# Feed-forward stage: token chunks of 384, 512, 512, 512 and 384 in place of six of 384

## The edit

The first and the last chunk keep 384 tokens, the three between take 512, so there are 60 steps in place of 72. Four output banks are in use, the second value bank moves to another bank, and there are four output tiles in SBUF. The buffers of tokens and activations grow; routing tables move into the same arena, and the expert stage's tiles are put in another order there. The norm of the last expert block is spread over steps 9, 10 and 11 of the first chunk and step 2 of the second. The first chunk and the last but one are now written out, and the loop runs over the two between.

```diff
-CHUNK = 3 * P
-NCH = N // CHUNK
+CHUNK, EDGE = 4 * P, 3 * P
+NCH = 2 + (N - 2 * EDGE) // CHUNK
...
-    def __init__(self, sem, sb):
+    def __init__(self, sem, arena, sb):
         self.sem = sem
-        self.part = sb("r_part", [P, B, 5, 2 * E])
-        self.fold = sb("r_fold", [P, P])
-        self.below = sb("r_below", [P, P])
+        place = arena.run(arena.CONSTS)
+        self.part = place("r_part", [P, B, 5, 2 * E])
+        self.fold = place("r_fold", [P, P])
+        self.below = place("r_below", [P, P])
+        self.rank_i, self.rank = place("r_rank_i", [P, NT, E], i32), place("r_rank", [P, NT, E])
+        self.col_i, self.col = place("r_col_i", [P, P], i32), place("r_col", [P, P])
...
         place = arena.run(arena.LATE)
+        self.y, self.sq = place("e_y", [P, KD, BT]), place("e_sq", [P, KD, BT])
+        self.pre, self.inv = place("e_pre", [P, BT]), place("e_inv", [P, BT])
         self.xhi, self.xlo = (place(n, [P, 2, KD, BT], f32r) for n in ("e_xhi", "e_xlo"))
         self.hhi, self.hlo = (place(n, [P, 3, BT], f32r) for n in ("e_hhi", "e_hlo"))
-        self.y, self.sq = place("e_y", [P, KD, BT]), place("e_sq", [P, KD, BT])
-        self.pre, self.inv = place("e_pre", [P, BT]), place("e_inv", [P, BT])
...
-    TPC = CHUNK // P
+    XSIDE, XLOW, ACTS, OUTS = 5952, 2048, 195840, 174080
     ORDER = [(w, j) for j in range(NPC) for w in "gvo"]
     DUE = {1: (4,), 2: (6,), 3: (7,), 4: (5,), 5: (8,), 6: (9,), 7: (10,), 9: (11,)}
     PREP, EARLY = 10, 4
-    LAST_SQUARES, LAST_SUM, LAST_ROOT = 2, 3, 4
+    LAST_SQUARES, LAST_SUM, LAST_ROOT, LAST_NORM = 9, 10, 11, 2
...
-        self.g_ps, self.v_ps = [banks.h[0][:, :], banks.x[0][:, :]], [banks.h[1][:, :], banks.y[:, 3, :]]
-        self.o_ps = [banks.y[:, t, :] for t in range(self.TPC)]
+        self.g_ps, self.v_ps = [banks.h[0][:, :], banks.x[0][:, :]], [banks.h[1][:, :], banks.x[1][:, :]]
+        self.o_ps = [banks.y[:, t, :] for t in range(CHUNK // P)]
+        self.last_ps = banks.y[:, 3, :]
+
+    def width(self, c, k=0):
+        c = c + k // KFF
+        return EDGE if isinstance(c, int) and c in (0, NCH - 1) else CHUNK
+
+    def begin(self, c):
+        return 0 if isinstance(c, int) and c == 0 else c * CHUNK - (CHUNK - EDGE)
+
+    def tiles(self, c):
+        return self.width(c) // P
...
     def each_inner(self, e, step):
-        step(0, 0, False)
-        step(0, 1, False)
-        with e.Fori(0, NCH - 1) as c:
+        for k in range(KFF + 2):
+            step(0, k, 2 <= k < KFF)
+        with e.Fori(1, NCH - 2) as c:
             for k in range(2, KFF + 2):
                 step(c, k, k < KFF)
+        for k in range(2, KFF + 2):
+            step(NCH - 2, k, k < KFF)
         for k in range(2, KFF):
             step(NCH - 1, k, False)
...
-            e.activation(self.eg[:, k % 2, :], self.g_ps[k % 2][:, 0:CHUNK], ACT.Exp, scale=-1.0).then_inc(self.s_e, 1)
+            w = self.width(c, k)
+            e.activation(self.eg[:, k % 2, 0:w], self.g_ps[k % 2][:, 0:w], ACT.Exp, scale=-1.0).then_inc(self.s_e, 1)
...
-            self.last(c, k, e, self.LAST_SQUARES, lambda: ex.squares_fold(e, used))
-            self.last(c, k, e, self.LAST_ROOT, last_norm)
+            self.last(c, k, self.LAST_SQUARES, lambda: ex.squares_fold(e, used))
+            if k == self.LAST_NORM and not isinstance(c, int):
+                with e.If(c == 1):
+                    last_norm()
...
-                        mm = e.matmul(acc[:, 0:CHUNK], a, b, start=(q == 0 and i == 0), stop=(q == KD - 1 and i == 2))
+                        mm = e.matmul(acc[:, 0:width], a, b, start=(q == 0 and i == 0), stop=(q == KD - 1 and i == 2))
...
-            for t in range(self.TPC):
+            for t in range(self.tiles(c)):
                 mm = outer_tile(f, t)
             mm.then_inc(self.s_b, 1)
...
-            self.last(c, k, e, self.LAST_SUM, lambda: ex.squares_sum(e, used))
+            self.last(c, k, self.LAST_SUM, lambda: ex.squares_sum(e, used, self.last_ps))
+            if isinstance(c, int) and c == 0 and k == KFF + 1:
+                e.wait_ge(ex.s_rt, sem.at(ex.s_rt, used))
+                sem.apart(e, used)
```

More of the change, by code:

```diff
@@ L763 @@
 class Arena:
-    SLAB, HALF_SLAB, RAW, XIN, XPAR, LATE, BYTES = 0, 65536, 131072, 147456, 155648, 167936, 204800
+    SLAB, HALF_SLAB, RAW, XIN, XPAR, LATE, CONSTS, BYTES = 0, 65536, 131072, 147456, 155648, 167936, 204800, 209408
     PT, FRONT = 0, 120448
@@ L799 @@
 class Routing:
-    def __init__(self, sem, sb):
+    def __init__(self, sem, arena, sb):
         self.sem = sem
-        self.part = sb("r_part", [P, B, 5, 2 * E])
-        self.fold = sb("r_fold", [P, P])
-        self.below = sb("r_below", [P, P])
+        place = arena.run(arena.CONSTS)
[4 more added lines that the diff above has]
+        self.col_i, self.col = place("r_col_i", [P, P], i32), place("r_col", [P, P])
         self.ones = sb("r_ones", [P, P])
         self.eps = sb("r_eps", [P, 1])
-        self.rank_i, self.rank = sb("r_rank_i", [P, NT, E], i32), sb("r_rank", [P, NT, E])
-        self.col_i, self.col = sb("r_col_i", [P, P], i32), sb("r_col", [P, P])
         self.tok_i, self.tok = sb("r_tok_i", [P, NT], i32), sb("r_tok", [P, NT])
@@ L1304, in step @@
                     with e.If(i > 0):
-                        self.squares_sum(e, i)
+                        self.squares_sum(e, i, banks.x[1])
             outer(i, 6)
@@ L1309, in tensor, with squares_sum, root @@
         return used
-    def squares_sum(self, e, n):
+    def squares_sum(self, e, n, bank):
         e.wait_ge(self.s_pre, self.sem.at(self.s_pre, n))
-        e.matmul(self.banks.x[1][:, 0:BT], self.rt.ones[:, :], self.pre[:, :], start=True, stop=True).then_inc(self.s_ss, 1)
-    def root(self, e, n):
+        e.matmul(bank[:, 0:BT], self.rt.ones[:, :], self.pre[:, :], start=True, stop=True).then_inc(self.s_ss, 1)
+    def root(self, e, n, bank):
         e.wait_ge(self.s_ss, self.sem.at(self.s_ss, n))
         e.wait_ge(self.s_ys, self.sem.at(self.s_ys, n - 1))
-        e.activation(self.inv[:, :], self.banks.x[1][:, 0:BT], ACT.Sqrt, bias=self.rt.eps[:, 0:1], scale=1.0 / DM)\
+        e.activation(self.inv[:, :], bank[:, 0:BT], ACT.Sqrt, bias=self.rt.eps[:, 0:1], scale=1.0 / DM)\
             .then_inc(self.s_rt, 1)
@@ L1374, in step @@
                     with e.If(i > 0):
-                        self.root(e, i)
+                        self.root(e, i, self.banks.x[1])
                     early(e, i, u)
@@ L1489, in __init__ @@
         self.eg = arena.at("f_eg", [P, 2, CHUNK], arena.HALF_SLAB + 5 * 12288)
-        self.x = arena.at("f_x", [P, 2, 2, KD * CHUNK], arena.XPAR, f32r)
-        self.x_raw = arena.at("f_x_raw", [P, 2, 2, KD * CHUNK], arena.XPAR)
-        place = arena.run(arena.LATE + 12288)
+        self.x = arena.at("f_x", [P, 2, self.XSIDE], arena.XPAR, f32r)
+        self.x_raw = arena.at("f_x_raw", [P, 2, self.XSIDE], arena.XPAR)
+        place = arena.run(self.ACTS)
         self.ahi, self.alo = (place(n, [P, 3, CHUNK], f32r) for n in ("f_ahi", "f_alo"))
-        self.ob = [arena.at(f"f_ob{t}", [P, DM], arena.SLAB + 61440 + 2048 * t) for t in range(2)] + [place("f_ob2", [P, DM])]
+        self.ob = [arena.at(f"f_ob{t}", [P, DM], (arena.SLAB + 61440 if t < 2 else self.OUTS - 4096) + 2048 * t) for t in range(4)]
         self.cols = sb("f_cols", [P, NT], i32)
@@ L1502, in __init__, with tile0 @@
             sem.loop("f_t" + n) for n in ("g", "v", "e", "c", "a", "al", "lo", "b", "o", "st"))
-        self.g_ps, self.v_ps = [banks.h[0][:, :], banks.x[0][:, :]], [banks.h[1][:, :], banks.y[:, 3, :]]
-        self.o_ps = [banks.y[:, t, :] for t in range(self.TPC)]
+        self.g_ps, self.v_ps = [banks.h[0][:, :], banks.x[0][:, :]], [banks.h[1][:, :], banks.x[1][:, :]]
[8 more added lines that the diff above has]
+        return self.width(c) // P
+    def tile0(self, c):
+        return 0 if isinstance(c, int) and c == 0 else c * (CHUNK // P) - (CHUNK - EDGE) // P
     def load(self, e, n):
@@ L1527, in load_x @@
     def load_x(self, e, c):
-        e.dma_start(self.x_raw[:, c % 2, 1, :].rearrange("p (k t) -> p k t", k=KD),
-                    self.xn[:, :, c * CHUNK:(c + 1) * CHUNK]).then_inc(self.s_x if c else self.s_x0, 16)
+        e.dma_start(self.x_of(c)[2].rearrange("p (k t) -> p k t", k=KD),
+                    self.xn[:, :, self.begin(c):self.begin(c) + self.width(c)]).then_inc(self.s_x if c else self.s_x0, 16)
     def which(self, w, j):
@@ L1547, in x_of @@
         par = slice(c % 2, c % 2 + 1) if isinstance(c, int) else bass.ds(c % 2, 1)
-        return [x[:, par, low, :].rearrange("p a s -> p (a s)") for x, low in ((self.x, 0), (self.x, 1), (self.x_raw, 1))]
+        n, low = KD * self.width(c), KD * EDGE if isinstance(c, int) and c == 0 else self.XLOW
+        return [x[:, par, a:a + n].rearrange("p a s -> p (a s)") for x, a in ((self.x, 0), (self.x, low), (self.x_raw, low))]
     def x_hi(self, e, c, make):
@@ L1560, in first_x_hi @@
```

(71 more changed lines are left out.)

## The computation

```python
def _moe2_ref(x, w_gate, w_val, w_out, rms_g):   # x: 2304 x 512, d_ff = 1536
    rms = np.sqrt(np.mean(x * x, axis=-1, keepdims=True) + 1e-06)
    xn = x / rms * rms_g
    g = xn @ w_gate
    silu = g * (1.0 / (1.0 + np.exp(-g)))
    val = xn @ w_val
    return (silu * val @ w_out).astype(np.float32)
```

## Where the time went without the edit

| | before |
|---|---|
| time, median of 3 runs | 1037.62 us (1036.63 to 1037.95) |
| the profiled execution: its own time | 1045.15 us |
| the profiled execution: span | 1043.3 us |
| TensorE busy | 995.9 us (95%) |
| TensorE weight loads | 902.3 us (86%) |
| VectorE busy | 783.9 us (75%) |
| ScalarE busy | 424.5 us (41%) |
| GpSimd busy | 202.1 us (19%) |
| VectorE reciprocals of the feed-forward (L1708) | 183.3 us, 72 of 2546 ns |

### Profiler output for the unedited kernel

The page is one execution under the profiler, slowest core; times in us unless marked ns, Lnnn a source line. Parts: engine busy times, 40 slices in busy tenths (PEclk is TensorE's granted clock), DMA queues, the critical chain, the costliest instruction groups (busy, mean ns, idle before and its releaser), DMA issues.

```text
span 1043.3 us, 28839 instructions
## 1 busy us (share of the span) xinstructions
PE 995.9 (95%) x10409; PEld 902.3 (86%) x10410; DVE 783.9 (75%) x1256; ACT 424.5 (41%) x848; POOL 202.1 (19%) x193
## 2 busy tenths in 40 slices
PE   5877999999988999999999999999999999999997
PEld 2356888878878999999999999999999999999996
DVE  8996899999958367656473699787777677777675
ACT  7974666666634255444352442221111221211211
POOL 1035555565403122212120000010100100100101
PEclk9988999999998999999999999999999999999999
DMA  3983757667427725515121610020100000000000
GB/s 142 305 299 131 255 187 250 225 202 267 146 46 238 258 65 197 213 50 214 53 83 50 241 55 1 1 73 11 60 0 27 33 0 30 30 0 0 31 1 31
DMA packets 67080, 117.33 MB, mean 112 GB/s; under 512 B 27137, under 2 KB 38449, under 8 KB 64993
## 3 DMA queue, kind: packets, MB, share of 16 engines
q1 hardware_dynamic: 63008, 103.45, 29.3%
q0 software_dynamic: 4032, 13.37, 3.9%
HBM read 91.41 MB, written 25.40 MB: 112 GB/s over the span
## 4 chain that ended last, share of the span: by engine, by line
PE 66%; DVE 2%; POOL 1%; issue 1%; DMA 0%; ACT 0%; POOLq 0%; DVEq 0%
PE psum L1753 28%; PE psum L1761 14%; PE psum L1266 11%; PE psum L1275 11%; PE psum L1252 1%; DVE f_eg L1708 0%; PE psum L1314 0%; DMA e_xin<-x_tokens,e_col 0%; PE psum L914 0%; POOL e_xin L1218 0%; POOL e_col L1214 0%; PE psum L1258 0%; PE psum L896 0%; DVE f_alo L1696 0%; ACT f_ahi L1668 0%
## 5 line engine op out<-in xcount | busy, mean ns | idle before, releaser
L1708 DVE RECIPROCAL f_eg<-f_eg 128x384 f32<-128x384 f32 x72 | 183.3, 2546 | 0.0
L1676 ACT ACTIVATE f_eg<-psum 128x384 f32<-128x384 f32 x72 | 35.5, 492 | 312.0 <-PE psum L1753 312.0
L1753 PE MATMUL psum<-f_x,f_ghi 128*128 (+1 forms) x576 | 147.5, 337 | 0.4 <-DVE f_x L1569 0.4
L1753 PE MATMUL psum<-f_x,f_vhi 128*128 (+1 forms) x576 | 146.1, 334 | 0.0
L695 ACT ACTIVATE a_pr<-a_sc,a_nmax 128x576 f32<-128x576 f32 x144 | 111.0, 771 | 61.8 <-DVE a_nmax L634 61.4
L634 DVE CUSTOM_DVE_ANT_0 a_sc<-psum,a_bias 128x576 f32<-128x576 f32 x144 | 104.5, 748 | 28.3 <-PE psum L462 27.1
L462 PE MATMUL psum<-a_khi,a_qs 128*128 128x288 f32 x320 | 102.0, 337 | 11.6 <-DVE a_nmax L634 11.5
L1753 PEld LDWEIGHTS psum<-f_x,f_ghi 128*128 128x128 f32 x576 | 105.8, 188 | 6.6 <-DVE f_x L1569 0.6
L1645 POOL DMA_INDIRECT out<-f_ob,f_cols x18 | 18.2, 1011 | 464.9 <-ACT f_ob L1662 317.0
L586 PE MATMUL psum<-a_pt,a_v 32*64 32x128 f32 (+1 forms) x4608 | 99.5, 299 | 8.1 <-issue 8.0
L645 DVE STREAM_TRANSPOSE a_pt<-a_pr 128x576 f32<-128x576 f32 x144 | 105.3, 759 | 0.0
(11 more groups left out here) (236 smaller groups left out, 2157.3 us busy)
## 6 DMA issues: line engine op xcount, KB each, us to landing
a_v<-v SPq DMA_DIRECT2D x16, 1152.0 KB, 5.5
e_raw<-ew SPq DMA_DIRECT2D x16, 1024.0 KB, 5.2
bias_ihj<-b_res SPq DMA_DIRECT2D x36, 288.0 KB, 2.8
a_bias<-bias_ihj SPq DMA_DIRECT2D x16, 576.0 KB, 6.4
a_qraw<-q SPq DMA_DIRECT2D x15, 576.0 KB, 4.4
a_kraw<-k SPq DMA_DIRECT2D x15, 576.0 KB, 5.3
xn_t<-e_yn SPq DMA_DIRECT2D x8, 576.0 KB, 3.1
x_tokens<-a_xp SPq DMA_DIRECT2D x64, 64.0 KB, 3.7
```

Of the source, the lines that this page charges most:

```text
L1676: e.activation(self.eg[:, k % 2, :], self.g_ps[k % 2][:, 0:CHUNK], ACT.Exp, scale=-1.0).then_inc(self.s_e, 1)
L1708: e.reciprocal(x, x).then_inc(self.s_c, 1)
L1753: mm = e.matmul(acc[:, 0:CHUNK], a, b, start=(q == 0 and i == 0), stop=(q == KD - 1 and i == 2))
```

## On the chip

The edit saved 0.67% of the run time.

The changed kernel takes 1032.28 us (median of 6 runs, 1030.84 to 1034.22), the kernel before beside it 1038.0 us: a ratio of 0.9933, 95% interval 0.9916 to 0.995.

What follows compares the result with a forecast made beforehand. The prediction took TensorE to bound the feed-forward. Cheaper 512-token steps would save 1.4 us at most, or one hiccup fewer per dropped step 0.4; it took 0.8, giving 1036.8 us, range 1035.0 to 1038.6.

Steps and rivals of the forecast that it cites:

- What bounds it: Feed-forward: TensorE bounds it, with no idle time shown, 6.27 us a step and 75.20 us a chunk of twelve steps.
- the price of a 512-column inner matmul: Feed-forward steps with 512 tokens: 231.1 ns a matmul, 8.32 us a step against 8.36, saving 1.4 us at most.
- the excess taken for a thing of the step: Gate half of each feed-forward step: one hiccup of 0.03 us a step, so twelve fewer steps save 0.4 us.
- The other terms: Other engines in the feed-forward keep their room: VectorE's step grows from 4.64 us to about 6.2 within 8.3.
- its reciprocal: VectorE's reciprocal in a feed-forward step grows from 2.55 us to 3.4.
- the four evictions: Evictions of the output banks: three of 1.58 us become four of about 2.1, with 5.5 us before TensorE needs the banks.
- The part behind the last outer matmul's start: End of the feed-forward: the tail stays that of a chunk of 384.
- The rival: First two chunks: last norm beside late weight splits, or longer VectorE chain, makes TensorE wait; about 1040.5 us, slower 0.12.

## Looking back

### Why the prediction was wrong

The forecast was 1036.8 us with 1035.0 as its lower end, and 71 chances in 100 for a difference within 0.2%; the time was 1032.28 us, 0.9933 of the kernel before.

**The cause.** TensorE bounds the feed-forward, and wider chunks let it do the same columns in fewer and more even matmuls. From start to start a matmul there takes 120.0 ns at 256 columns (in a kernel with chunks of 256), 173.3 at 384 and 226.7 at 512. That is (226.7 - 173.3) / 128 = 0.417 ns, or 1 / 2.4, for each column plus a fixed 13.3 ns for each matmul. So 288 matmuls fewer save 288 x 13.3 ns = 3.8 us. And a step that mixes inner matmuls (gate and value products) of 384 columns with outer ones (output weights) of 512 takes 6.267 us, where 24 x 173.3 + 9 x 226.7 is 6.200; a step with 512 throughout takes 8.16 us, 36 x 226.7, without any excess. The mixed steps fall by 48, since only those of the first and the last chunk are left; that is 48 x 0.067 = 3.2 us. Together 7.0 us, and the traces give 451.75 - 444.69 = 7.06 us for the stage, from the start of its first inner matmul to that of its last outer one. With every chunk set back to 384 and all the rest of the change kept the kernel took 1039.70 us against 1038.89 for the kernel before, and 451.74 us in the stage: the width is the whole of it.

**What bounds it: right.** The forecast said that TensorE bounds the stage. It was busy in 451.60 of 451.75 us before and in 444.55 of 444.69 after; the gain came out of its own matmuls.

**The step that failed: the price of a 512-column inner matmul.** I took it from the nearest row of that width, the outer matmuls of a step of the kernel before, at 231.1 ns, and set 174.6 beside it for 384. Both were inflated, the outer ones by 4.4 ns each and the first six of the gate half by 0.026 us together, because they stood beside each other. As 174.6 / 384 and 231.1 / 512 are nearly equal, I read "cost goes by columns, there is next to no fixed part" out of two disturbed numbers. It was the outer number that hid the constant: the value half of the same step was clean at 173.3 ns, and 173.3 / 384 and 231.1 / 512 are both 0.451. The new step was priced at 8.32 us and took 8.16, which over 36 steps is 5.8 us. So the saving came out as 1.4 us at most, with 0.8 us taken, and it measured 7.1 (36 x (8.356 - 8.16), where 8.356 is 6.267 x 4/3). The trace of the kernel before had another clean number: in the expert stage, where all matmuls with the experts' weights have 288 columns.

```profile
470.35 0.30 PE L1275 MATMUL psum<-e_hhi,e_w2hi 128*128 128x288 f32 x1
...
475.15 0.29 PE L1266 MATMUL psum<-e_xhi,e_w1hi 128*128 128x288 f32 x1
```

36 matmuls in 4.80 us are 133.3 ns each, 13.3 more than 288 / 2.4. The straight line through 133.3 ns at 288 and 173.3 at 384 gives 226.7 at 512, and with it the step would have been 36 x 226.7 ns, 8.16 us.

**The second step that failed: the excess taken for a thing of the step.** I saw the gate half at 2.11 us beside the value half's 2.08, called the difference one hiccup a step and let it fall with the number of steps, 0.4 us in all. It was more than twice as large in each step, 0.067 us with the outer part, and it went away in 48 steps and not in twelve, since only steps with 384 tokens have it: 3.2 us. (These 3.2 us are part of the 7.1, not added to them.)

**What the excess is, as far as the runs tell.** It comes from mixing widths. With the outer matmuls of the kernel before cut to 384 columns (a part of the output left out) all were 173.3 ns apart. With two slices' outer matmuls done together in the kernel before, the first nine took 2.08 us and the next nine 2.04, and two steps took 12.467 us in place of 12.534. With the outer block cut in two in the steps of the changed kernel that are 512 wide throughout nothing changed, 444.69 us. But it is no fixed price for each change of width: cutting the block in the 384-token steps doubled the changes and cost 0.46 us in the stage, where 3.1 to 4.7 were expected, and with chunks of 256 a step took 4.26 us, only 0.02 over its clean 4.24. Why matmuls are disturbed for a while after the width changes, and what part of the queue or the array it is, stays open.

**The fixed part.** The Trainium skill, in TensorE: Matmul & The Clock Gate, section Back-to-back issue gap, gives N / 2.4 + 2.5 ns (N is the number of columns) as the gap of isolated matmuls at full clock, and about 131 ns at 512 columns for a stream of pairs of weight load and matmul. The form of the first agrees with this case's traces and its size does not: here 13.3 ns stand in place of 2.5. The second is not met either, with 226.7 ns at 512 columns. Each float32r matmul here has a weight load of its own, shown with 188 ns in the kernel before:

```profile
L1753 PEld LDWEIGHTS psum<-f_x,f_ghi 128*128 128x128 f32 x576 | 105.8, 188 | 6.6 <-DVE f_x L1569 0.6
```

No run here shows which of the two, the loads or the data type, makes the difference.

**The other terms: right.** VectorE was busy 71.41 of 97.92 us in a chunk of 512, 5.95 us a step where about 6.2 was forecast; its reciprocal took 3.35 us (3.4), the four evictions 2.07 us (2.1). The part behind the last outer matmul's start was 6.58 us before and after. None of them made TensorE wait. The rival, that the last norm beside the weight splits makes TensorE wait in the first chunks, did not happen. VectorE's room is small there all the same: when the changed kernel did the outer matmuls of two slices together from the first steps on, TensorE had a wait of 0.5 us on VectorE.

### What to carry to other kernels

Where TensorE is the bound, price a new matmul width by distances between starts from two widths, each from a stretch in which only that width runs, and fit columns / 2.4 plus a constant; a row from a mixed stretch can hide the constant altogether. Every matmul pays the constant, here 13.3 ns, so fewer and wider ones pay it less often. A little more comes from giving all matmuls of a loop one width, or else from grouping those of the odd width. A gain of 0.7% in a stage whose length repeats to 0.04 us is better read from that length in the trace than from a ratio of medians that is known to 0.2%.

### What the runs showed of the hardware that was not expected

Between 256-, 288-, 384- and 512-column float32r matmuls the distance of starts was 120.0, 133.3, 173.3 and 226.7 ns at the granted clock of 1.00 (its level of 2.4 GHz): the same 13.3 ns each time, though every one had a weight load that the traces show with 188 to 192 ns, longer than the first three of these distances. After a change between 384 and 512 columns about nine wide and six narrow matmuls were a few ns off, 0.067 us in a step, and then the distance was exact again. With 256 and 512 columns it was only 0.02 us in a step.
